# Sigmoid issued ahead of the first convolution tap on ScalarE, in an attention and gated-MLP kernel

### What is the reference?

```python
# q, k, v: (B=4, H=8, S=576, D=64); moe_w_in (512, 1024); moe_conv_w (3, 1024); moe_w_out (1024, 512)
attn_out = softmax(rotate(q) @ rotate(k).T / sqrt(D)) @ v
x = attn_out.transpose(0, 2, 1, 3).reshape(B, S, H * D)
h = np.maximum(x @ w_in, 0.0)
hp = np.concatenate([zeros, h, zeros], axis=1)       # one row of padding on each side
for k in range(3):
    conv_out += conv_w[k][None, None, :] * hp[:, k:k + S, :]
gate = 1.0 / (1.0 + np.exp(-conv_out))
return h * gate @ w_out
```

### What was edited?

In each step of the MLP loop on ScalarE, the sigmoid of the unit before is issued ahead of the first tap of the present unit, and no longer behind it. The lists of the other engines and all waits stay as they were.

```diff
                     if n < UNITS:
                         relu(b, n)
+                    if 1 <= n <= UNITS:
+                        sigmoid(b, n - 1)
                     if n < UNITS:
                         first_tap(b, n)
-                    if 1 <= n <= UNITS:
-                        sigmoid(b, n - 1)
                     if n == UNITS + 1 and not last:
                         load_table(ACT.Exp)
                     if n >= 2:
```

### What does the profiler show before the change?

The page is one execution under the profiler, slowest core; times in us unless marked ns, Lnnn a source line. Parts: engine busy times, 40 slices in busy tenths (PEclk is TensorE's granted clock), DMA queues, the critical chain, the costliest instruction groups (busy, mean ns, idle before and its releaser), DMA issues.

```text
span 563.5 us, 16249 instructions
## 1 busy us (share of the span) xinstructions
PE 451.3 (80%) x6784; PEld 403.2 (72%) x6784; DVE 419.0 (74%) x796; ACT 282.5 (50%) x655; POOL 199.2 (35%) x277
## 2 busy tenths in 40 slices
PE   0036679778999699886999698887999698888996
PEld 0025557677999477676999586677999486688996
DVE  5889477777975988786995979886995979846431
ACT  1233555535675454435575545435675444436452
POOL 4321487632322245421332244421332245422221
PEclk9997598888999798799999689899999689898999
DMA  6698420124757101233757102224767102200011
GB/s 209 187 275 234 191 87 11 78 87 127 211 158 221 44 26 64 86 96 108 212 153 225 52 3 88 85 92 115 198 180 211 52 9 81 86 3 1 2 44 42
DMA packets 24362, 62.47 MB, mean 111 GB/s; under 512 B 3296, under 2 KB 7392, under 8 KB 21984
## 3 DMA queue, kind: packets, MB, share of 16 engines
q1 hardware_dynamic: 24288, 61.43, 35.7%
HBM read 42.55 MB, written 4.72 MB: 84 GB/s over the span
## 4 chain that ended last, share of the span: by engine, by line
PE 59%; DVE 18%; issue 8%; DMA 6%; POOL 5%; ACT 4%; SPq 1%; POOLq 0%; DVEq 0%; ACTq 0%
PE banks L369 14%; PE banks L403 6%; PE banks L401 6%; PE banks L402 6%; DVE neg_max L613 6%; PE banks L341 6%; PE banks L385 5%; PE banks L387 5%; PE banks L386 5%; DVE turned L642 4%; PE banks L342 4%; DMA xs<-qk_swapped_dram 2%; DVE x_lo L647 2%; DMA KL<-Q 2%; POOL P L775 2%
## 5 line engine op out<-in xcount | busy, mean ns | idle before, releaser
L478 ACT ACTIVATE P<-banks,neg_max 128x576 f32<-128x576 f32 x144 | 106.7, 741 | 135.0 <-DVE neg_max L613 134.3
L341 PE MATMUL banks<-K,Q 128*128 128x288 f32 x256 | 96.1, 386 | 74.9 <-ACT P L478 40.9
L613 DVE TENSOR_REDUCE neg_max<-banks 128x1 f32<-128x576 f32 x144 | 106.7, 741 | 48.8 <-PE banks L342 41.4
L341 PEld LDWEIGHTS banks<-K,Q 128*128 128x128 f32 x256 | 57.2, 223 | 102.1 <-ACT P L478 51.3
L775 POOL TENSOR_SCALAR P<-P,recip 128x576 f32<-128x576 f32 x124 | 92.0, 753 | 103.1 <-DVE recip L630 102.4
L779 POOL TENSOR_TENSOR u_lo<-u,u_hi 128x288 fp32r<-128x288 f32 x64 | 59.2, 925 | 169.0 <-ACT u_hi L511 169.0
L642 DVE STREAM_TRANSPOSE turned<-P 128x576 f32<-128x576 f32 x144 | 109.3, 761 | 4.1 <-PE banks L369 3.9
L369 PE MATMUL banks<-turned,V 32*64 32x160 f32 (+1 forms) x4608 | 104.9, 310 | 9.1 <-issue 6.3
L369 PEld LDWEIGHTS banks<-turned,V 32*64 32x64 f32 x4608 | 84.5, 140 | 22.0 <-issue 18.5
L653 DVE SCALAR_TENSOR_TENSOR conv<-banks,taps,conv 128x288 f32<-128x288 f32 x128 | 64.8, 509 | 38.4 <-ACT conv L500 38.0
L385 PE MATMUL banks<-x_hi,wi_hi 128*128 128x290 f32 x256 | 79.9, 312 | 12.7 <-DVE u L661 8.9
(11 more groups left out here) (50 smaller groups left out, 612.2 us busy)
## 6 DMA issues: line engine op xcount, KB each, us to landing
V<-v_rows_dram SPq DMA_DIRECT2D x16, 1152.0 KB, 5.6
xc<-qk_dram SPq DMA_DIRECT2D x28, 288.0 KB, 3.0
xs<-qk_swapped_dram SPq DMA_DIRECT2D x28, 288.0 KB, 4.3
KL<-Q SPq DMA_DIRECT2D x32, 144.0 KB, 4.3
Q<-K SPq DMA_DIRECT2D x32, 144.0 KB, 4.0
K<-K SPq DMA_DIRECT2D x32, 144.0 KB, 3.6
y_dram<-y_sb SPq DMA_DIRECT2D x8, 576.0 KB, 3.3
wi_raw<-w_in_dram SPq DMA_DIRECT2D x1, 2048.0 KB, 8.1
```

Of the source, the lines that this page charges most:

```text
L341: nc.tensor.matmul(out, Q[:, h, qc], K[:, h, cols], start=True, stop=False)
L478: nc.scalar.activation(dst, src, ACT.Exp, bias=neg_max[:, c:c + 1], scale=1.0, accum_out=row_sum[:, c:c + 1]).then_inc(exps, 1)
L613: nc.vector.tensor_reduce(out=neg_max[:, c:c + 1], in_=banks[:, 2 * (t % 2):2 * (t % 2) + 2, 0:HALF], axis=AX.XY, op=ALU.max, negate=True) ...
```

### How fast was the old version?

| what | value |
|---|---|
| median of 3 runs | 565.33 us (561.65 to 567.35) |
| the profiled execution: time, span | 565.33 us, 563.5 us |
| mean granted TensorE clock | 0.913 |
| TensorE busy | 451.3 us, 80% |
| VectorE busy | 419.0 us, 74% |
| ScalarE busy | 282.5 us, 50% |
| TensorE idle before L385, ended by the gate product L661 | 8.9 us, 6 times, longest 1.9 |
| ScalarE idle before L500 (first tap), ended by L661 | 18.2 us, 17 times, longest 2.8 |
| ScalarE idle before L505 (sigmoid), ended by the taps L653 | 4.0 us, 8 times, longest 0.7 |

### What was expected?

TensorE was taken to set the pace in mid-stage, with the loss at stage starts, where it waits for gate products: 3 x 1.2 + 1.8 = 5.4 us, 565.3 + 5.4 = 570.7 us, range 567.0 to 575.5.

### What happened to the run time?

Slower: a run takes 0.89% more time than it did.

The changed kernel takes 566.96 us (564.88 to 570.83), the kernel before 562.08 us (557.62 to 567.35), each the median of 20 executions. The ratio is 1.0089, with a 95% interval of 1.0067 to 1.0109: slower by 5.0 us (0.0089 x 562.08), between 3.8 and 6.1.

A forecast was written before the change was run, and what follows sets the result against it.

The forecast's parts named there:

- first term: Start of an MLP stage: the gate product of unit 0 moves from 132.99 to about 134.0, by 1.0 us.
- second terms: Stage start, second gate product: about 1.2 us late in batches 0 to 2; batch 3, loop 2.6 us, loses 1.8.
- Absorbed in the middle: Middle of an MLP stage: gate product needed three units later, so 0.44 us more or less on ScalarE is absorbed.
- way to no change: Stage start: slow matmuls after the idle time cost as much as the added wait and hide it; 565.5 us.

### Why the prediction came out right, and where its sum was off

**What is compared.** The prediction put 5.4 us on top of 565.3, the median of three executions; over twenty the kernel before takes 562.08 us. So its 570.7 us, and its range from 567.0 on, stand 3.3 us too high against the measured 566.96. What can be judged is the added time: 5.4 us forecast, with 1.7 to 10.2 as the range, and 5.0 measured.

**The main cause.** The changed kernel is 5.0 us slower (3.8 to 6.1) because, at the start of each MLP stage, TensorE waits longer for the first gate product: 2.66 to 2.70 us instead of 1.89 in the four batches. ScalarE now writes the first tap of the next unit behind the sigmoid, and VectorE's list has the second tap of that unit ahead of the gate product. With the new order in steps 1 and 2 of each stage's loop alone the kernel lost 4.3 us (2.2 to 6.5); with it in all other steps alone, 0.7 (-1.0 to 2.4).

**The mechanism was right.** The prediction said that the sigmoid would start no earlier, since it waits for VectorE, while the first tap of the next unit would be pushed behind it, and with it VectorE's second tap, which its list puts ahead of the gate product. The trace shows each link. The sigmoid starts 1.64 us behind the first tap of unit 0 in both kernels (132.02 - 130.38, before 132.51 - 130.87). VectorE idles for 0.90 us for the first tap; the sigmoid needed for the gate product has been done for 0.86 us when the product starts (133.32 - 132.46). With VectorE's gate product put ahead of its second tap as well, the wait fell back to 1.9 us and the loss to 2.1 us (0.2 to 4.0).

**The first term was a little too large.** The prediction moved the first gate product by 1.0 us; it moved by 0.82. The sum laid the pieces end to end, but they overlap in the records: the sigmoid starts at 132.02 and the first tap behind it at 132.37, 0.35 us later, not 0.44, and the gate product starts 0.44 us after the start of a tap of 0.52.

**The second terms were mis-sized too.** For the batches with rotation work the prediction put the second gate product 1.2 us late, 0.2 more than the first. The two are 2.56 us apart before (135.55 - 132.99) and 2.55 after: nothing is added. For batch 3 it had a loop of 2.6 us and a loss of 1.8 (its own figures, 1.0 + 2.6 - 1.65, give 1.95); the loop takes 2.21 us, where it was 1.52 (513.18 - 511.66), and the idle time added is 0.81 + 0.35 = 1.16. So 3 x 0.81 + 1.16 = 3.6 us of idle time at the starts, where the prediction had 5.4. The 0.35 is an understatement: the profile counts the matmul before a wait as busy to its modelled end. By the starts of the matmuls a loop of 2.21 us beside a hidden tile of 1.6 (12 matmuls, about 0.13 apart) costs 0.6, and the starts come to 3.8 us.

**"Absorbed in the middle" was wrong, by about what was lacking.** The prediction looked only at the three units of slack before a hidden tile needs its bank. It overlooked ScalarE's copy of the finished half of y out of PSUM, which has far less: in the kernel before, TensorE came 0.28 us after its end (164.12 - 163.84). The slower loop (5.49 us for two units with rotation work, before 5.16) used that up and added waits of 0.46 and 0.8 us in two of the batches. With 3.6 the sum of the idle times is 4.8 us; by the starts of the matmuls the two waits cost 0.64 and 0.96 us, and the sum is 3.8 + 1.6 = 5.4. Measured are 5.0 us (3.8 to 6.1). That the forecast of 5.4 was so near is luck in part: too much at the starts stood for what it had left out in the middle. The waits in the middle are shown by the traces alone: with the new order from step 3 on only, the time is 0.7 us longer (-1.0 to 2.4), which is not told from nothing.

**The way to no change did not carry.** It was that slow matmuls behind the idle time would hide the added wait. In two of the four stages of the profiled pair this is what is seen. From the last matmul ahead of the first wait to the first output matmul, the four stages took 7.28, 6.44, 6.44 and 7.04 us before, and 7.26, 7.56, 7.25 and 6.92 us in the changed kernel: nothing lost in the first and the last. But such stretches do not belong to one of the kernels. The windows of the kernel before, and then of the changed kernel, over the first and second stage start (after the span of each window: busy us of PE, PEld, DVE, ACT and POOL, each with its count; then the granted clock, DMA share, GB/s):

```profile
128.00:140.00 12.00, 9.71 (x58) 8.88 (x57) 9.51 (x20) 8.09 (x22) 2.39 (x3) 0.86 0.38 112
257.00:270.00 13.00, 10.11 (x72) 9.41 (x71) 11.14 (x24) 8.18 (x21) 3.43 (x3) 1.00 0.36 106
```

```profile
128.00:140.00 12.00, 8.24 (x58) 7.54 (x57) 8.96 (x19) 7.05 (x19) 1.60 (x2) 1.00 0.41 114
257.00:270.00 13.00, 10.34 (x62) 10.11 (x62) 9.23 (x19) 7.41 (x19) 2.62 (x3) 0.81 0.23 65
```

The kernel before had the fall of the clock in the first of these (0.86) and in the last of its four stage starts (0.87 from 508 to 521 us), the changed one has it in the second alone (0.81). In batch 0 before, the matmuls followed each other about 0.24 us apart from 134.59 on, where 0.13 is usual: part of the stretch ran at 1.2 GHz instead of 2.4, beginning 1.1 us after TensorE had resumed from the 1.89 us wait. Such a stretch hides the wait for the second gate product, about 0.7 us (0.66 to 0.70 where the clock stays up), and takes longer than it hides, 7.28 us beside 6.44. With the order changed in steps 1 and 2 alone it fell on the third and fourth stage. Over many executions nothing is left of it: the mean granted clock is 0.928 over the 36 executions on record of the changed kernel and 0.927 over 29 of the kernel before, and the added wait shows in the medians. The Trainium skill (TensorE: Matmul & The Clock Gate, What's actually happening) calls the number of slow matmuls at a kernel's start variable from run to run. These traces show the like in the middle of a kernel: behind equal waits of 1.89 us the clock fell in two stages of the kernel before and stayed up in the other two.

### What carries over to other kernels?

An instruction that waits for another engine blocks all that stands behind it in its own engine's list. Before one is moved ahead, ask what the displaced one releases, and in which order the engine on the other side takes the two: here the sigmoid started no earlier, and the first tap behind it reached TensorE through VectorE's list as 0.82 us of delay. Slack in the steady state says nothing of the start of a stage, where the consumer has run ahead, nor of a rare instruction such as the copy of y; check these two places one by one. And compare one profile of each kernel with care: here the added time at two of the four stage starts was hidden in the profiled pair, while the medians show it whole.

### What did the hardware show unexpectedly?

GpSimd and VectorE held each other up when both read two operands from SBUF: GpSimd's subtraction for the low part, `u_lo`, takes 0.81 us alone and 1.41 to 1.55 beside VectorE's multiplication by the sines in the rotation. Or the multiplication takes 1.36 instead of 0.75 when `u_lo` has begun 0.26 us before it, and `u_lo` then takes 1.01. The Trainium skill (SBUF — State Buffer, Who interferes with whom) has these engines share a port pair that one of them holds alone; the trace agrees, since one of the two instructions pays most of the other's time (0.61 to 0.74 us) and they do not both run at half pace. With VectorE's gate product put ahead of its second tap, a shift of 0.26 us between the two engines decided which one paid, and with it the pace of the loop: 6.03 us for two units with ScalarE's old order, 5.42 with its new one.
